# Token mixing of the last three batches with split tokens and a split U, and an unrolled perceptron loop

## What was changed

In the perceptron stage the transposed tokens are split like every other operand. ScalarE writes the high part `tok_hi`, VectorE the low part `tok_lo`, and `mix_down` becomes two fp32r products with one stationary `u4_sb`. That one now holds the high part of U in its first 96 columns and the low part of U in its last 32, so that the rows of the sum are three times U_hi·x and once U_lo·x. The fp32 original stays in `u4_raw`, which batch 0 still uses with fp32 products. TensorE transposes straight from `x_t`, and GpSimd's copies into the ring, its `one` operand and their semaphore go. The loop over batches 1 and 2 is written out on every engine. In the first stage `v_low` splits one group of 32 rows instead of two, and `g_low` subtracts 32 rows instead of 64 and sets the other 32 to zero.

```diff
@@ first stage, tensor
-                    pe.wait_ge(v_split, 2)
+                    pe.wait_ge(v_split, 1)
@@ first stage, vector
             def v_low():
+                rows = slice(RANK, 2 * RANK)
                 dve.wait_ge(v_hi_done, 1)
-                for j in (1, 3):
-                    rows = slice(RANK * j, RANK * j + RANK)
-                    nc.vector.tensor_tensor(v4_sb[rows], v_stage[rows], v4_sb[rows].bitcast(F32), ALU.subtract
-                                            ).then_inc(v_split, 1)
+                nc.vector.tensor_tensor(v4_sb[rows], v_stage[rows], v4_sb[rows].bitcast(F32), ALU.subtract
+                                        ).then_inc(v_split, 1)
             def g_low():
+                rows = slice(2 * RANK, 3 * RANK)
                 dve.wait_ge(g_hi_done, 1)
-                nc.vector.tensor_tensor(g4_sb[2 * RANK:P], psum[2 * RANK:P, G_BANK], g4_sb[2 * RANK:P].bitcast(F32),
+                nc.vector.memset(g4_sb[3 * RANK:P].bitcast(F32), 0.0)
+                nc.vector.tensor_tensor(g4_sb[rows], psum[rows, G_BANK], g4_sb[rows].bitcast(F32),
                                         ALU.subtract).then_inc(g_ready, 1)
@@ second stage
-def batch_loop(engine, batch):
-    batch(0, True, False)
-    with engine.Fori(1, B - 1) as b:
-        batch(b, False, False)
-    batch(B - 1, False, True)
+def batch_loop(batch):
+    for b in range(B):
+        batch(b, b == 0, b == B - 1)
@@ second stage, gpsimd
-            def copy_tokens(b):
-                for k in range(5):
...
-                    nc.gpsimd.tensor_tensor(x_ring[:, k % 2, :, 0:rows],
-                                            x_t[:, bass.ds(b * DB, DB), PAD + k * P:PAD + k * P + rows],
-                                            one[:].unsqueeze(2).broadcast_to([P, DB, rows]), ALU.mult
-                                            ).then_inc(x_copied, 1)
@@ second stage, tensor
             def transpose_tokens(b, k):
-                n = (b - 1) * 5 + k
-                until(pe, x_copied, n + 1)
+                n, rows, start = (b - 1) * 5 + k, TB_ROWS[k], PAD + k * P
...
-                src = x_ring[:, k % 2]
                 for d in range(DB):
-                    mm = nc.tensor.transpose(psum[:, T_BANK, d * P:(d + 1) * P], src[:, d, :], ident[:])
+                    mm = nc.tensor.transpose(psum[0:rows, T_BANK, d * P:(d + 1) * P],
+                                             x_t[:, b * DB + d, start:start + rows], ident[:])
             def mix_down(b, k):
+                if b == 1 and k == 0:
+                    pe.wait_ge(u4_ready, 1)
                 until(pe, tok_evac, (b - 1) * 5 + k + 1)
-                nc.tensor.matmul(psum[:, G_BANK, :], u4_sb[:, k], x_tok[:], start=(k == 0),
+                nc.tensor.matmul(psum[:, G_BANK, :], u4_sb[:, k], tok_hi[:], start=(k == 0), stop=False)
+                nc.tensor.matmul(psum[:, G_BANK, :], u4_sb[:, k], tok_lo[:], start=False,
                                  stop=(k == 4)).then_inc(tok_used, 1)
@@ second stage, scalar
             def copy_token_block(b, k):
                 n = (b - 1) * 5 + k
+                rows = TB_ROWS[k]
                 until(act, tok_ready, n + 1)
                 until(act, tok_used, n)
-                nc.scalar.copy(x_tok[:], psum[:, T_BANK]).then_inc(tok_evac, 1)
+                nc.scalar.copy(tok_hi[0:rows], psum[0:rows, T_BANK]).then_inc(tok_hi_done, 1)
+            def u4_high():
+                nc.scalar.copy(u4_sb[:, :, 0:3 * RANK], u4_raw[:, :, 0:3 * RANK]).then_inc(u4_hi_done, 1)
@@ second stage, vector; u4_high and u4_low at unit 10 of batch 0, token_low(b + 1, u - 14) at units 14 to 18
+            def u4_low():
+                dve.wait_ge(u4_hi_done, 1)
+                nc.vector.tensor_tensor(u4_sb[:, :, 3 * RANK:P], u4_raw[:, :, 3 * RANK:P],
+                                        u4_sb[:, :, 0:RANK].bitcast(F32), ALU.subtract).then_inc(u4_ready, 1)
+            def token_low(b, k):
+                n, rows = (b - 1) * 5 + k, TB_ROWS[k]
+                until(dve, tok_hi_done, n + 1)
+                nc.vector.tensor_tensor(tok_lo[0:rows], psum[0:rows, T_BANK], tok_hi[0:rows].bitcast(F32),
+                                        ALU.subtract).then_inc(tok_evac, 1)
             def g_low(b):
+                rows = slice(2 * RANK, 3 * RANK)
                 until(dve, g_hi_done, b)
-                nc.vector.tensor_tensor(g4_sb[2 * RANK:P], psum[2 * RANK:P, G_BANK], g4_sb[2 * RANK:P].bitcast(F32),
+                nc.vector.tensor_tensor(g4_sb[rows], psum[rows, G_BANK], g4_sb[rows].bitcast(F32),
                                         ALU.subtract).then_inc(g_ready, 1)
@@ memory: one overlay for the mixing's tiles
-            [("x_ring", [P, 2, DB, P], F32), ("x_tok", [P, DM], F32), ("u4_sb", [P, 5, P], F32),
+            [("first_gap", [P, DM + 3 * P], F32), ("first_tok", [P, DM], F32), ("u4_raw", [P, 5, P], F32)],
+            [("tok_lo", [P, DM], F32R), ("mixing_gap", [P, 3 * P], F32), ("tok_hi", [P, DM], F32R), ("u4_sb", [P, 5, P], F32R),
              ("v4_sb", [P, S], F32R), ("g4_sb", [P, DM], F32R)])
```

More of the change, by code:

```diff
@@ L609, in mixing_and_perceptron @@
     h_lo = sb("h_lo", [P, 2, CHUNK], F32R)
-    one = sb("one_b", [P, 1])
     term = sb("term", [P, 2, CHUNK])
-    x_ring, x_tok, u4_sb, v4_sb, g4_sb = mixing
+    tok_lo, _, tok_hi, u4_sb, v4_sb, g4_sb, u4_raw = mixing
     w2_stage, _ = stages(conv)
@@ L618, in mixing_and_perceptron @@
     w2_in = [sem(f"w2_in{i}") for i in range(2)]
-    one_ready = sem("one_b_ready")
+    u4_hi_done = sem("u4_hi_done"); u4_ready = sem("u4_ready")
     w_val_in = [sem(f"w_val_in{i}") for i in range(2)]
@@ L622, in mixing_and_perceptron @@
     w2_hi_done = sem("w2_hi_done"); w2_ready = sem("w2_ready")
-    x_copied = sem("x_copied"); tok_ready = sem("tok_ready_b"); tok_evac = sem("tok_evac_b"); tok_used = sem("tok_used")
+    tok_ready = sem("tok_ready_b"); tok_hi_done = sem("tok_hi_done"); tok_evac = sem("tok_evac_b"); tok_used = sem("tok_used")
     g_hi_done = sem("g_hi_done_b"); g_ready = sem("g_ready_b")
@@ L664, in _ @@
         def _(pool):
-            nc.gpsimd.memset(one[:], 1.0).then_inc(one_ready, 1)
-            pool.wait_ge(one_ready, 1)
-            def copy_tokens(b):
-                for k in range(5):
-                    n = (b - 1) * 5 + k
-                    until(pool, x_copied, n)
-                    rows = TB_ROWS[k]
-                    until(pool, tok_ready, n if k == 0 else n - 1)
-                    nc.gpsimd.tensor_tensor(x_ring[:, k % 2, :, 0:rows],
-                                            x_t[:, bass.ds(b * DB, DB), PAD + k * P:PAD + k * P + rows],
-                                            one[:].unsqueeze(2).broadcast_to([P, DB, rows]), ALU.mult
-                                            ).then_inc(x_copied, 1)
             def convolve(b, half):
@@ L694, in batch @@
                     pool.wait_ge(conv_step, b * (2 * CONV_STEPS))
-                if not last:
-                    copy_tokens(b + 1)
-                    pool.wait_ge(x_copied, b * 5 + 5)
                 convolve(b, 0)
-            batch_loop(pool, batch)
+            batch_loop(batch)
         @block.tensor
@@ L781, in batch @@
                             mix_up(b + 1, 0, u - 24)
-            batch_loop(pe, batch)
+            batch_loop(batch)
             output(B - 1, 2 * FB - 1)
@@ L842, in batch @@
                     if not last:
+                        if first and u == 10:
+                            u4_high()
                         if 14 <= u < 19:
@@ L850, in _ @@
             w2_high(0)
-            batch_loop(act, batch)
+            batch_loop(batch)
         @block.vector
         def _(dve):
+            def u4_low():
[7 more added lines that the diff above has]
+                                        ALU.subtract).then_inc(tok_evac, 1)
             def g_low(b):
+                rows = slice(2 * RANK, 3 * RANK)
                 until(dve, g_hi_done, b)
-                nc.vector.tensor_tensor(g4_sb[2 * RANK:P], psum[2 * RANK:P, G_BANK], g4_sb[2 * RANK:P].bitcast(F32),
+                nc.vector.tensor_tensor(g4_sb[rows], psum[rows, G_BANK], g4_sb[rows].bitcast(F32),
                                         ALU.subtract).then_inc(g_ready, 1)
@@ L921, in batch @@
                     if not last:
+                        if first and u == 10:
+                            u4_low()
+                        if 14 <= u < 19:
+                            token_low(b + 1, u - 14)
                         if u == 20:
@@ L929, in _ @@
             w2_low(0)
-            batch_loop(dve, batch)
+            batch_loop(batch)
             residual(B - 1, 1)
@@ L1120, in build @@
         x_t = ctx.enter_context(nc.sbuf_tensor("x_t", [P, B * DB, SPAD], F32))
-        (w1_stage, v_tail), (w_val_hi, w_val_stage), mixing = overlay(
+        (w1_stage, v_tail), (w_val_hi, w_val_stage), first_mixing, mixing = overlay(
             nc, ctx,
@@ L1145, in build @@
```

(8 more changed lines are left out.)

## The program it belongs to

```python
batch, seq, d_model = (4, 576, 512)
rank = 32

def _moe_ref(x, U, V, w_ch1, w_ch2) -> np.ndarray:
    xt = x.transpose(0, 2, 1)
    h = xt @ U @ V
    u = x + h.transpose(0, 2, 1)
    ch = np.maximum(u @ w_ch1, 0.0) @ w_ch2
    return (u + ch).astype(np.float32)
```

## Where the time went without the edit

| | |
|---|---|
| timed runs, median (range) | 875.73 us (874.82 to 876.68) |
| the profiled execution's own time | 876.0 us |
| its span | 874.1 us |
| TensorE (PE) busy over the span | 852.4 us, 98% |
| VectorE (DVE) busy | 440.8 us, 50% |
| ScalarE (ACT) busy | 385.8 us, 44% |
| GpSimd (POOL) busy | 410.0 us, 47% |
| perceptron stage, first product to the last stage's first | about 330.4 to 766.7 us |
| PE busy in 436 to 546, 546 to 656, 656 to 766 us | 110.0, 108.7, 109.9 us of 110 |
| DVE busy in the same three stretches | 26.6, 26.4, 34.1 us |

### Its profile

The page is one execution under the profiler, slowest core; times in us unless marked ns, Lnnn a source line. Parts: engine busy times, 40 slices in busy tenths (PEclk is TensorE's granted clock), DMA queues, the critical chain, the costliest instruction groups (busy, mean ns, idle before and its releaser), DMA issues. The chain is left out here.

```text
span 874.1 us, 19406 instructions
## 1 busy us (share of the span) xinstructions
PE 852.4 (98%) x7104; PEld 782.3 (90%) x7104; DVE 440.8 (50%) x981; ACT 385.8 (44%) x933; POOL 410.0 (47%) x306
## 2 busy tenths in 40 slices
PE   5999999999999998999999999999999999989998
PEld 4888888888888868999999999999999999989887
DVE  6888888888888865421232112221122323375331
ACT  5888888888888843321211112111121112243331
POOL 5997777766773001028056290461904519083000
PEclk9999999999999998999999999999999999999999
DMA  7544333444332002200000000000000102032211
GB/s 174 122 109 109 80 80 83 105 113 96 80 80 77 12 1 78 79 26 14 15 1 29 1 1 28 2 28 1 1 28 1 52 1 73 28 109 86 104 69 68
DMA packets 27734, 49.03 MB, mean 56 GB/s; under 512 B 5344, under 2 KB 14112, under 8 KB 27680
## 3 DMA queue, kind: packets, MB, share of 16 engines
q1 hardware_dynamic: 24944, 43.54, 18.6%
q10 hardware_dynamic: 2736, 4.72, 1.5%
HBM read 38.81 MB, written 8.85 MB: 55 GB/s over the span
## 5 line engine op out<-in xcount | busy, mean ns | idle before, releaser
L875 DVE SCALAR_TENSOR_TENSOR h_lo<-psum,h_hi 128x288 fp32r<-128x288 f32 x128 | 58.6, 458 | 290.9 <-ACT h_hi L808 290.9
L808 ACT ACTIVATE h_hi<-psum 128x288 fp32r<-128x288 f32 x128 | 52.7, 412 | 258.2 <-PE psum L745 258.2
L743 PE MATMUL psum<-u_split,w_hi 128*128 128x288 f32 x512 | 158.7, 310 | 4.3 <-PEq L166 3.1
L745 PE MATMUL psum<-u_split,w_lo 128*128 128x288 f32 x512 | 152.7, 298 | 0.0
L744 PE MATMUL psum<-u_split,w_hi 128*128 128x288 f32 x512 | 152.3, 297 | 0.0
L499 DVE TENSOR_REDUCE neg_max<-psum 128x1 f32<-128x576 f32 (+1 forms) x160 | 120.8, 755 | 28.2 <-PE psum L285 24.8
L508 DVE SCALAR_TENSOR_TENSOR probs<-psum,thresh,exp_scores 128x576 f32<-128x576 f32 (+1 forms) x160 | 128.2, 801 | 0.8 <-ACT exp_scores L399 0.8
L284 PE MATMUL psum<-qk_split 128*128 128x288 f32 (+1 forms) x320 | 106.4, 348 | 10.4 <-DVE qk_split L487 9.5
L399 ACT ACTIVATE exp_scores<-psum,neg_max 128x576 f32<-128x576 f32 (+1 forms) x160 | 116.3, 727 | 0.0
L417 ACT COPY probs_t<-psum 128x512 f32<-128x512 f32 (+1 forms) x160 | 86.6, 541 | 55.4 <-PE psum L295 55.3
L743 PEld LDWEIGHTS psum<-u_split,w_hi 128*128 128x128 f32 x512 | 97.5, 190 | 8.3 <-issue 8.3
(11 more groups left out here) (118 smaller groups left out, 1801.6 us busy)
## 6 DMA issues: line engine op xcount, KB each, us to landing
qk_raw<-in_qk SPq DMA_DIRECT2D x60, 288.0 KB, 4.7
out<-o_sb ACTq DMA_DIRECT2D x18, 256.0 KB, 2.0
w_stage<-in_w SPq DMA_DIRECT2D x16, 256.0 KB, 2.8
v_main<-in_v SPq DMA_DIRECT2D x16, 256.0 KB, 2.8
conv<-in_w SPq DMA_DIRECT2D x16, 256.0 KB, 2.7
conv_dram<-conv SPq DMA_DIRECT2D x7, 576.0 KB, 2.9
gates<-conv_dram SPq DMA_DIRECT2D x7, 576.0 KB, 3.7
probs<-in_qk SPq DMA_DIRECT2D x4, 288.0 KB, 4.8
```

The lines of the kernel that those rows point to most:

```text
L743: nc.tensor.matmul(out, w1_hi[:, cols], u_hi[:, half, d], start=(d == 0), stop=False)
L745: mm = nc.tensor.matmul(out, w1_lo[:, cols], u_hi[:, half, d], start=False, stop=(d == DB - 1))
```

## Measured

Faster: a run takes 0.69% less time than it did.

The change makes the kernel faster by 0.7%: a median of 870.36 us (869.08 to 872.30, 6 runs) against 876.73 us (874.82 to 878.14, 6 runs) for the kernel before on the same occasions, a ratio of 0.9931 with a 95% interval of 0.9912 to 0.9949. The profiled execution of the changed kernel took 869.15 us with a span of 867.33 us, 6.7 us less than the 874.07 us before.

The account below looks back on a forecast made before the run. TensorE was taken to bound the changed stage. From 875.7 us, 5.9 us for the split products and 1.3 us for the loop's stop came off and 0.4 us for the memset was added: 868.9 us; predicted 869.0, range 867.2 to 871.4 us.

Parts of the forecast that it names:

- TensorE alone counts in this stage: Perceptron stage, all four batches: TensorE's products follow without a gap except one stop of 1.3 us, so its own work counts.
- removing GpSimd's copies: Token copies in the perceptron stage: they never held TensorE up, so their removal gives nothing.
- The split products: `mix_down` in the perceptron stage: 0.87 us becomes 0.47 us, saving 0.39 us a block, 5.9 us over 15 blocks.
- The estimate by columns: `mix_down`: from 0.13 us for an fp32r product of 288 columns, one of 512 costs about 0.24 us, two 0.47 us.
- The loop: Loop over batches 1 and 2: writing it out should take away TensorE's 1.3 us stop, put down to the jump back.
- The memset: End of first stage, before the subtraction TensorE waits for: all on the path, 0.4 us lost, upper bound 0.69 us.
- The chain over ScalarE, VectorE and one PSUM bank: Rival, each block: TensorE waits the whole new subtraction, 15 times 0.69 us, 10.4 us, ending at 879.3 us; slower overall: 0.02.

## Afterwards

### Why the prediction was right

The forecast was 869.0 us, a gain of 6.7 us, with a range of 867.2 to 871.4 us; the measured median is 870.36 us, a gain of 6.4 us by the medians, and a second set of executions gave 868.96 us. Of the 1.4 us between forecast and median, 1.0 us is that the forecast started from 875.7 us for the kernel before, which took 876.7 us on the same occasions. The main cause of the gain is that each of the 15 token-mixing products of the last three batches, one fp32 product of 0.87 us in two passes, became two fp32r products of 0.23 us each, in a stage in which TensorE is idle nowhere but at the loop's jump: 5.9 us. The rest is the loop's stop, 1.5 us, less a memset that was put on the path, 0.6 us.

- **TensorE alone counts in this stage.** The forecast took from the profile that TensorE has no idle time between the perceptron's products, so that only its own work matters. A third product a block, added for the test, cost 3.4 us, 0.23 us each, with nothing hidden; removing GpSimd's copies with everything else of the change but the split gave nothing beyond the loop's stop (the stage, low-clock time taken out, was 432.00 us with the copies gone and 432.02 us with them).
- **The split products, forecast 5.9 us.** Measured 5.9 us, between the stage's 432.00 us with all but the split and 426.08 us with it. In the timeline a block takes 0.40 us less from start to start. The estimate by columns, 0.24 us for 512 from 0.13 us for 288, was good: 0.23 us was measured. The forecast's own numbers, 0.87 less 0.47 us, give 0.40 us a block and 6.0 us, where it wrote 0.39 and 5.9.
- **The loop, forecast 1.3 us.** The stop is TensorE's own: with the loop written out on TensorE alone the stage, low-clock time taken out, shrank by 1.5 us; with it written out on all the other engines the stop stayed (1.85 us from start to start instead of 1.56) and the stage grew by 0.3 us. The forecast used the idle time of the waits, 1.3 us; the distance of the starts, 1.56 us where 0.13 is normal, was the better measure.
- **The memset, forecast 0.4 us against.** It sets spare rows of g, the sum of the token mixing of batch 0, to zero while TensorE waits for g. It took 0.48 us and lengthened that wait from 0.43 to 1.05 us. With it moved to the start of the kernel the wait was 0.42 us again, so it costs 0.63 us. The sign was right and the term 0.2 us too small. The term for the loop was 0.2 us too small the other way, so that the two cancel in the sum; that is luck.
- **The chain over ScalarE, VectorE and one PSUM bank, named as the strongest way to lose.** The token block is copied by ScalarE, subtracted by VectorE, and only then may the next one enter the bank. This chain has a slack of 1.65 us a block. One more subtraction of 0.7 us in it cost nothing, three more cost 9.8 us. So the rival was a real mechanism, and was 1.65 us a block away.
- **What the forecast did not see** is the scatter. Executions of one kernel differ by up to 3 us, and a good part goes with how long TensorE runs at its lower clock after the idle time between the stages: 1.4 to 2.8 us of loss in the traces of the kernels that leave that idle time. The traces of before and after, 2.76 and 2.59 us, happened to lie close together, so nearly all of their difference of 6.7 us is that of the change. By the terms it would be 5.9 + 1.5 - 0.6 = 6.8 us.

Open is what TensorE does in the stop of 1.4 us at its jump, and why the timed gain of the loop written out on TensorE alone (3 us by the medians, 1.9 us at equal clock) is more than the 1.5 us of the trace. Why the clock falls at one place in one execution and not in the next is open too.

### What to carry to other kernels

Where one engine is never idle, price a change by the distances between the starts of that engine's instructions, and count everything on other engines as free up to a slack that can be read off: here 1.65 us a block between the end of the added subtraction and TensorE's next use of the bank. Look at what a change puts on the short serial stretches between the stages; a memset of 0.48 us behind the wrong wait cost a tenth of the gain. And when a difference of 1 or 2 us is at stake, compare the granted clock at the same place of both traces before giving the difference to the change.

### What the runs showed of the hardware

- TensorE's fp32r products of 128x288 start 0.133 us apart at a granted clock of 1.00 (the 2.4 GHz level) and 0.24 us apart at 0.50 (1.2 GHz). Those of 128x512 stand 0.23 us apart; a fp32 product of 128x512 is two records 0.43 us apart, and delays what follows by 0.87 us in all.
- The granted clock is at 0.50 after the idle time and comes back to 1.00 only while TensorE is at work again, and not at a fixed point. Behind the same 3.1 us of idle time 10 to 23 distances of 0.24 us were counted, and in two traces the engine made 5 and 8 products at the full clock before it fell. In the last stage the clock fell behind an idle time of 1.9 us in two traces (windows of 10 us at 0.90 and 0.84), and stayed at 1.00 behind 1.9 to 2.0 us in four others. Filling 2.4 of the 3.1 us with useless products kept the clock at 1.00 there; the median was then 1.3 us lower, with overlapping intervals. The Trainium skill says the same in kind in TensorE: Matmul & The Clock Gate, Part 1: the clock gate has two rates, 1.2 and 2.4 GHz, idleness brings the lower one, and the number of slow products varies from run to run. The traces agree: a granted clock of 0.50 or 1.00, and 10 to 23 slow distances.
- A mean granted clock that is lower by 0.002 over the span goes with 0.9 to 1.5 us: the kernel before took 877.2 us in 10 executions at 0.994, 876.3 us in 37 at 0.996 and 874.9 us in 5 at 0.998.
- A subtraction on VectorE from PSUM takes 0.69 us for 512 elements a partition, whether on 32, 64 or 128 partitions, and a memset of 32x512 fp32 elements takes 0.48 us.
- A loop on TensorE costs 1.4 to 1.7 us at its jump back, beyond the normal distance of the starts, and nothing that the trace shows at its entry and exit; written out on the other engines alone it gained nothing (876.87 us, a ratio of 0.9997).
